# Order of the small matmuls inside an attention visit: keys-queries and state products mixed by array quarter

## What was changed

The order of the products within a visit is changed. The scores go by the column half that they write, both heads to the same half, and in visits 2 to 7 pairs of carried products to the other column half stand between them. `half_done` is now raised inside that sequence instead of behind the last carried product. In visits 0 and 1 all scores of one column half come ahead of those of the other; in 8 and 9 the same holds for the carried products. State-update products run in the order LAST, behind the wait for `half_done`, and the wait for the scores stands ahead of the values products (in visit 1 ahead of the state products). The number of products and their operands are the same.

```diff
+        def score(b, u, c, h, p):
+            s = u % 2
+            start = first_batch(b) or c == 0 and not (u > 1 and (h, p) == (1, 0))
+            return nc.tensor.matmul(bank[score_banks(b, u)[h]][held(h, p), Q_STEP * c:Q_STEP * (c + 1)],
+                                    k_end[s][rows(h), sub(2 * c + p)], q_slot(u)[rows(h), 2 * c + p, :],
+                                    start=start, stop=True, skip_group_check=True)
...
+        def scores_to(b, u, c, out):
+            score(b, u, c, 0, out)
+            return score(b, u, c, 1, 1 - out)
...
-        LATE = [(c, h, p) for r in range(CPH + 1)
-                for c, h, p in ((r, 0, 0), (r, 0, 1), (r, 1, 1), (r - 1, 1, 0)) if 0 <= c < CPH]
+        LAST = ((0, 0), (1, 1), (0, 1), (1, 0))
...
-            for c, h, p in LATE:
-                if not first_batch(b) and c == 0 and (h, p) == (0, 1) and u + 1 < UNITS:
-                    pe.wait_ge(S["scores_ready"], n + 2)
-                if not first_batch(b) and c == 0 and (h, p) == (1, 0) and u > 0:
-                    pe.wait_ge(S["half_done"], n)
+            if not first_batch(b) and u > 0:
+                pe.wait_ge(S["half_done"], n)
+            for c, h, p in [(c, h, p) for c in range(CPH) for h, p in LAST]:
...
+        def carried_to(b, u, c, p):
+            carried(b, u, c, 0, p)
+            return carried(b, u, c, 1, p)
...
         def pe_group(pe, b, k):
             n = UNITS * b + k
-            if k < UNITS:
-                pe_scores(pe, b, k).then_inc(S["scores_ready"], 1)
-            if k > 1:
-                pe_carried(pe, b, k - 2).then_inc(S["half_done"], 1)
+            first_half = k % 2 == 0
+            if 1 < k < UNITS:
+                scores_to(b, k, 0, 0)
+                carried_to(b, k - 2, 0, 1)
+                carried_to(b, k - 2, 1, 1)
+                scores_to(b, k, 1, 0)
+                carried_to(b, k - 2, 2, 1)
+                scores_to(b, k, 0, 1)
+                scores_to(b, k, 2, 0).then_inc(S["half_done"], 1)
+                scores_to(b, k, 1, 1)
+                if not first_half:
+                    carried_to(b, k - 2, 0, 0)
+                carried_to(b, k - 2, 1, 0)
+                if not first_half:
+                    scores_to(b, k, 2, 1).then_inc(S["scores_ready"], 1)
+                    carried_to(b, k - 2, 2, 0)
+                else:
+                    carried_to(b, k - 2, 2, 0)
+                    scores_to(b, k, 2, 1).then_inc(S["scores_ready"], 1)
+            elif k < 2:
+                for c in range(CPH):
+                    scores_to(b, k, c, 0)
+                for c in range(CPH):
+                    last = scores_to(b, k, c, 1)
+                last.then_inc(S["scores_ready"], 1)
+            else:
+                for c in range(CPH):
+                    last = carried_to(b, k - 2, c, 1)
+                last.then_inc(S["half_done"], 1)
+                for c in range(1 if first_half else 0, CPH):
+                    carried_to(b, k - 2, c, 0)
             if 0 < k <= UNITS:
+                if k == 1:
+                    pe.wait_ge(S["scores_ready"], n + 1)
                 pe_state(pe, b, k - 1)
             if k > 1:
+                if k < UNITS:
+                    pe.wait_ge(S["scores_ready"], n + 1)
                 pe.wait_ge(S["half_done"], n - 1)
                 pe_values(pe, b, k - 2).then_inc(S["y_ready"], 1)
```

More of the change, by code:

```diff
@@ L388, in act_ends @@
             nc.scalar.activation(ends[s][0:PAIR_ROWS, :, 1:SUBS + 1], each, ACT.Copy).then_inc(S["ends_done"], 1)
+        def score(b, u, c, h, p):
[4 more added lines that the diff above has]
+                                    start=start, stop=True, skip_group_check=True)
         def pe_scores(pe, b, u):
-            n, s = UNITS * b + u, u % 2
-            i, j = score_banks(b, u)
+            n = UNITS * b + u
             if first_batch(b):
@@ L399, in pe_scores @@
                 for p in range(2):
[L400 to L404, removed]
-            return last
+                    for h in range(2):
+                        last = score(b, u, c, h, p)
+            return last
+        def scores_to(b, u, c, out):
+            score(b, u, c, 0, out)
+            return score(b, u, c, 1, 1 - out)
         def act_k_nat(act, b, u):
@@ L512, in pe_values, with carried @@
             return last
+        def carried(b, u, c, h, p):
+            begins = not first_batch(b) and c == (1 if u % 2 == 0 and p == 0 else 0)
+            return nc.tensor.matmul(y_tile(bank[y_banks(b)[h]], p, c), q_slot(u)[rows(h), 2 * c + p, HEAD_DIM:],
+                                    state_of(b, u, h, 2 * c + p), start=begins and (h == 0 or p == 1 or u + 2 >= UNITS),
+                                    stop=first_batch(b), skip_group_check=True)
+        def carried_to(b, u, c, p):
+            carried(b, u, c, 0, p)
+            return carried(b, u, c, 1, p)
         def pe_carried(pe, b, u):
@@ L519, in pe_carried @@
             for g in range(1 if u % 2 == 0 else 0, SUBS):
[L520 to L525, removed]
+                last = carried_to(b, u, *divmod(g, 2))
             return last
```

## What the kernel has to compute

```python
# attention, 4 batches x 8 heads x 768 steps x 48 channels
state = alpha[:, :, t, :, None] * state + einsum('bhd,bhde', k[t], v[t])
y[:, :, t] = einsum('bhd,bhde->bhe', q[t], state)
# MLP: x is (4, 768, 384)
u = x + (x.T @ U @ V).T
x = u + relu(u @ w_ch1) @ w_ch2          # hidden width 1536
# second block
theta = x @ w_theta
y = w_tok_r @ (x * cos(theta)) + w_tok_i @ (x * sin(theta))
u = x + y
out = u + relu(u @ w_ch)
```

## Where the time went without the edit

| | |
|---|---|
| median of 3 runs | 679.47 us (678.92 to 680.62) |
| profiled execution | 677.9 us, its span 676.1 us |
| TensorE matmul busy | 657.1 us, 97% of the span |
| VectorE, ScalarE, GpSimd busy | 50%, 38%, 37% |
| granted TensorE clock, mean of the span | 0.997 |
| TensorE busy from 100 to 400 us | 99.7% |
| chain that ended last | TensorE 93% |

### Profiler output for the unedited kernel

How to read it: one execution, slowest core, us unless ns; L and a number is a source line. 1 busy time by engine, 2 the same in 40 slices (tenths; PEclk the granted TensorE clock), 3 DMA queues, 4 the chain that set the end, 5 groups by cost and what they waited for, 6 DMA issues and landing times.

```text
span 676.1 us, 15739 instructions
## 1 busy us (share of the span) xinstructions
PE 657.1 (97%) x6360; PEld 629.1 (93%) x6360; DVE 336.7 (50%) x540; ACT 260.1 (38%) x540; POOL 252.1 (37%) x253
## 2 busy tenths in 40 slices
PE   7798999999999999999999999999999999999998
PEld 4577899999999899999999999999999999999998
DVE  7758776327555227555233125565544552554522
ACT  4564554323444333544323343344323431432220
POOL 5665783112333113332111384146333630633220
PEclk8999999999999999999999999999999999999999
DMA  9862614006304007201001722040022004002101
GB/s 266 233 179 77 169 39 117 2 1 185 90 3 116 2 1 194 81 2 37 2 1 60 256 82 94 17 136 23 1 95 93 23 35 152 23 0 79 62 0 71
DMA packets 25353, 52.36 MB, mean 77 GB/s; under 512 B 2144, under 2 KB 18128, under 8 KB 25296
## 3 DMA queue, kind: packets, MB, share of 16 engines
q1 hardware_dynamic: 25296, 51.52, 25.0%
HBM read 42.08 MB, written 9.44 MB: 76 GB/s over the span
## 4 chain that ended last, share of the span: by engine, by line
PE 93%; DVE 2%; issue 2%; ACT 2%; POOL 0%; DVEq 0%; ACTq 0%; POOLq 0%
PE banks L711 23%; PE banks L741 21%; PE banks L1079 21%; PE banks L1151 6%; PE banks L997 5%; PE banks L402 3%; PE banks L1054 2%; PE banks L451 2%; PE banks L523 2%; PE banks L508 2%; PE banks L1449 2%; PE banks L659 1%; PE banks L605 1%; DVE tokiL L248 1%; PE banks L664 1%
## 5 line engine op out<-in xcount | busy, mean ns | idle before, releaser
L725 DVE SCALAR_TENSOR_TENSOR hidL<-banks,hidH 128x384 fp32r<-128x384 f32 x96 | 53.3, 555 | 120.4 <-ACT hidH L721 120.3
L711 PE MATMUL banks<-uH,w1H 128*128 128x384 f32 x288 | 100.1, 347 | 0.4 <-ACT uH L691 0.4
L741 PE MATMUL banks<-hidH,w2H 128*128 128x384 f32 x288 | 96.6, 335 | 1.3 <-ACT x_nat L592 0.7
L711 PE MATMUL banks<-uL,w1H 128*128 128x384 f32 x288 | 96.7, 336 | 0.0
L711 PE MATMUL banks<-uH,w1L 128*128 128x384 f32 x288 | 96.6, 336 | 0.0
L741 PE MATMUL banks<-hidH,w2L 128*128 128x384 f32 x288 | 96.5, 335 | 0.0
L741 PE MATMUL banks<-hidL,w2H 128*128 128x384 f32 x288 | 96.3, 334 | 0.0
L721 ACT ACTIVATE hidH<-banks 128x384 fp32r<-128x384 f32 x96 | 47.0, 490 | 95.1 <-PE banks L711 95.1
L380 POOL TENSOR_TENSOR k_end<-qka_sb,tail 112x384 f32<-112x384 f32 x32 | 30.2, 944 | 82.0 <-DVE tail L343 80.4
L1137 POOL TENSOR_TENSOR u2L<-x_res,u2H 128x384 fp32r<-128x384 f32 x24 | 24.4, 1017 | 95.5 <-ACT u2H L1131 95.5
L711 PEld LDWEIGHTS banks<-uH,w1H 128*128 128x128 f32 x288 | 54.1, 188 | 2.6 <-issue 0.7
(11 more groups left out here) (130 smaller groups left out, 1406.0 us busy)
## 6 DMA issues: line engine op xcount, KB each, us to landing
qka_sb<-qka SPq DMA_DIRECT2D x31, 507.1 KB, 6.6
v_sb<-v_nat SPq DMA_DIRECT2D x32, 144.0 KB, 6.5
stage<-w SPq DMA_DIRECT2D x6, 768.0 KB, 9.0
x_dram<-u_t SPq DMA_DIRECT2D x8, 576.0 KB, 3.8
x_f<-x_dram SPq DMA_DIRECT2D x12, 384.0 KB, 4.1
x_res<-x_dram SPq DMA_DIRECT2D x8, 576.0 KB, 4.2
out_t<-stage SPq DMA_DIRECT2D x24, 192.0 KB, 1.9
stage<-tok_r_t SPq DMA_DIRECT2D x3, 768.0 KB, 4.3
```

The lines of the kernel that those rows point to most:

```text
L711: last = nc.tensor.matmul(ps[:, 0:HALF], w[:, f, P * k:P * (k + 1)], x[half][:, k, :], start=(k == 0 and i == 0), stop=(k == DM_TILES - 1 ...
L725: nc.vector.scalar_tensor_tensor(hidL[s % 2][:], hid_ps[s % 2][:, 0:HALF], 0.0, hidH[s % 2][:].bitcast(F32), ALU.max, ALU.subtract).then_i ...
L741: last = nc.tensor.matmul(acc[m][:, 0:HALF], w[:, f, P * m:P * (m + 1)], x[s % 2][:], start=(f == 0 and i == 0), stop=(f == F_TILES - 1 an ...
```

## Measured

New time over old: 0.996, so close to no change.

| | before | after |
|---|---|---|
| median | 679.79 us | 677.21 us |
| ratio | | 0.996 (95% interval 0.9944 to 0.9975) |
| profiled execution, its span | 677.9, 676.1 us | 674.16, 672.2 us |

The kernel became 0.4% faster, about 2.7 us (1.7 to 3.8). The chain of the kernel after answers to the earlier trace rows: start us, us, what. L394 are scores, L520 carried products, L455 state updates, L512 values, L751 the MLP's hidden matmuls that follow.

What follows compares the result with a forecast made beforehand. TensorE was taken to bound the kernel in the MLP stretch with visits. Mixing -1.8, earlier half_done -2.4 and visits 0 and 1 +1.2 summed to -3.0 us: predicted 676.5 us, range 672.5 to 680.5.

Steps and rivals of the forecast that it cites:

- the wait gives back 0.1 us in 24 visits, 2.4 us: In the state updates, instructions in flight dip from 22 to 14 at the half_done wait; raising it earlier returns about 2.4 us.
- scores and carried products fill all four quarters better when mixed, 0.1 us in 18 visits, 1.8 us: In middle visits, scores and carried products take 1.07 us, about 0.8 with full quarters; mixing wins a third to a half.
- the estimate of 0.8 us: Time that a middle visit's scores and carried products need if all quarters are full, against 1.07 us now.
- visits 0 and 1 alternate between two quarters, 0.2 us lost in six: Visits 0 and 1 have nothing to mix; their scores alternate between only two quarters, costing 1.2 us in all.
- the premise that the length of a visit goes straight into the time: In the MLP stretch with visits, nothing else ends later than TensorE, so what a visit gets shorter is time won.
- The bound of 1.15 us: Scores of visits 0 and 1: 12 instructions of 96 ns per column half over two quarters, 1.15 us against 0.74.
- The way it could have ended slower: Products in the same column half delay each other: 0.3 us in 24 visits, half_done's gain lost, about 686 us; slower 0.17.

## Looking back

### Why the time fell as forecast, and where the sum was off

The forecast was 676.5 us, 3.0 less than before; the measured gain is about 2.7 us. Its sign and size were right, but of its three terms one was zero and one nearly twice as large.

**The main cause.** State products must wait until the carried products that write the same half of a PSUM bank have landed. Before the change the last carried products came right ahead of the state products, and the wait stood between the sixth and the seventh of these twelve: by the records the raising instruction starts 0.91 us after the first score of the visit, the semaphore rises 0.26 to 0.28 us after that start, and the seventh state product starts at 1.21 (even visits) or 1.23 us (odd). The change issues these carried products first and fills the time until they land with scores: the raising instruction starts at 0.54 us, the semaphore has risen at 0.83, and the first state product of an odd visit starts at 0.96 without a wait (of an even one at 0.87, so that some 0.03 us of waiting may be left). State updates and values together take 0.80 us instead of 1.02 in an odd visit; over 18 middle visits, even and odd, it is -4.1 us. That the early increment makes the gain was shown by moving only it back to the last carried product: the order of all products stayed, the middle visits grew from 1.72 and 1.76 to 1.94 and 2.12 us, and the kernel took 680.44 us, no faster than the 679.17 of before. Putting only the order of the state updates back changed next to nothing (676.40 us). No run moved the wait or the increment alone in the kernel before.

**Step "the wait gives back 0.1 us in 24 visits, 2.4 us": mechanism right, size off.** It gave 0.22 to 0.23 us in 18 visits. The estimate read one dip in the instructions in flight as the whole stall; the records show a second gap of 60 ns behind the first of 76, and a slower pace around them. Visits 8, counted among the 24, became 0.09 us longer. In them half_done is raised 0.33 us after the first product and the first product behind its wait starts at 0.62 us, in both kernels; but before six state products ran ahead of the wait, and now none does. Visit 9 got 0.03 shorter.

**Step "scores and carried products fill all four quarters better when mixed, 0.1 us in 18 visits, 1.8 us": failed.** From the first score to the first state update an odd visit takes 0.960 us in both traces, an even one 0.843 before and 0.875 after. The step took 24 score instructions in 0.74 us, at 96 ns each, for three busy quarters of four. But the records before show that scores start in groups of four, as many as there are quarters, and that the groups follow each other every 96 ns (the second comes 146 ns after the first), the time that the step gives to one instruction alone: no quarter stands empty. Where the changed kernel uses only two quarters, at the start of visit 0, they come in pairs, again every 96 ns. The 0.74 us contains the passage of the last group through the array; from the first score to the first carried product it is 0.63 us. The carried products were mis-sized as well: their groups of four follow each other every 58 ns, not the 41 ns that the estimate of 0.8 us needs for 48 columns. Six groups of each make 0.92 us, of 0.96: there was next to nothing for another order to fill. What mixing does instead is to give TensorE work while half_done lands. With all scores first, then the carried products, and the increment behind the first half of these, it was raised at the same 0.91 us as before with no state product ahead of the wait; the visits took 2.047 us and the kernel 682.75 us, slower than before.

**Step "visits 0 and 1 alternate between two quarters, 0.2 us lost in six": right.** The visits became 0.24 us longer each, 1.4 us. With their scores put back into the order that goes round all four quarters, visit 0 returned from 0.98 to 0.74 us and the kernel took 675.74 us, a ratio of 0.9945 to before, where the changed kernel has 0.996. So some 1.0 us of the 1.4 reaches the time, and the profiles say where the rest goes. In batch 1 TensorE stands idle behind visit 0 (1.67 us before): from the start of visit 0 to that of visit 1 it is 9.54 us before and 9.53 after, and from there to visit 2 only 0.07 more. So the premise that the length of a visit goes straight into the time does not hold for visits 0 and 1 of batch 1. The bound of 1.15 us, from 96 ns for each instruction in two quarters one half after the other, was too high, as 0.98 came out: by the spacing of the records the scores of the second column half start 0.26 us after the first product, while those of the first half go on until 0.53, and in between all four quarters are at work.

**The way it could have ended slower** was that two products of the same column half hold each other up everywhere (7.2 us in 24 visits, which makes 686.7 us rather than 686). They don't: in every trace the two of a pair start some 7 ns apart. In visits 0 and 1 the pairs of one half cost time because two quarters stand empty at the start and at the end; in the middle visits the mixed carried products use those quarters.

The sum by measured lengths is -4.1 for the middle visits, +1.4 for visits 0 and 1, +0.2 for 8 and 9: -2.5 us, inside the measured -3.8 to -1.7. That the forecast of -3.0 came so near owes something to luck: the 1.8 us of the term that failed and the 1.7 us that the wait gave beyond its 2.4 nearly cancel.

The Trainium skill says in TensorEngine Tiling (Array Packing), Key Properties, that different tiles of the array can load weights and multiply in parallel. The trace agrees: four score instructions in four quarters start within 20 ns, though each record is 0.26 to 0.31 us long. The Trainium skill also says in TensorE: Matmul & The Clock Gate, Part 3, that matmuls keep strict program order. The start times of the records here speak against it for products in different quarters: in an odd visit of the changed kernel the first four score instructions stand ahead of all carried ones in the program, but two of them start at 202.054 and 202.060, then four carried ones until 202.166, and the other two scores only at 202.201 and 202.207. The measurement decides.

Open: In the profile of the changed kernel visits 3 and 4 of batch 2 are 0.19 and 0.65 us longer than their like, with a pause among the values products. The chain there:

```profile
194.65 0.36 PE banks L512 x15
195.01 0.34 issue
195.35 0.32 PE banks L512 x3
```

Three of the four other variants of the changed kernel show the same two visits longer, by 0.1 to 0.47 us; the one with the late increment and the kernel before don't. In batch 1 every kernel has one longer pause about visit 2: before it lies among the values products (1.58 us, the visit takes 3.74), in the changed kernel behind the visit. What TensorE waits for in these pauses was not tried.

### What to carry to other kernels

When TensorE waits for its own products, look at how far the raising product stands ahead of the waiting one: here it takes 0.29 to 0.37 us from the start of the one to the start of the other. Put the products that others must follow first, and independent ones between. The fill was worth nothing without the early increment (middle visits of 1.94 and 2.12 us). Look up in the trace when the semaphore really rises: with nothing mixed it was raised at the same 0.91 us as before, though it stood earlier in the program. Before you take a share of the array for idle, look at the distance between the starts of its products: a row of the chain also contains the passage of the last one. Where there is no fill, keep the order that goes round all quarters: an order made for the mixed case cost 1.4 us in the visits that have nothing to mix, of which some 1.0 us reached the time.

### What the runs showed of the hardware

- From the start of the instruction that raises a semaphore to the start of the first product behind its wait it took 0.29 us (visit 8, before and after), 0.30 and 0.32 us (middle visits before) and 0.37 us (visit 7 with the late increment), though such an instruction's own record is only 0.22 us long. The first product starts some 0.04 us after the semaphore has risen.
- Four float32 instructions of 112 columns in four quarters start within 20 ns, and the next four 96 ns after the first (146 ns at the start of a visit); with 48 columns it is 58 ns. Columns fell to 0.43 and the time to 0.60, so short products cost more than their share.
- With two column halves one after the other, 24 instructions of 112 columns take 1.33 times as long as round all four quarters (0.98 for 0.74 us), not twice, since the second half starts 0.26 us after the first.
- Products in different quarters start out of program order: two carried products of 48 columns got ahead of the second instructions of two scores issued before them.
